# Four changes of order in an attention and two-layer feed-forward kernel

## The edit

In the first column of the second product the P3 block sum of the next unit goes from before the last lower halves to behind them. In the last product T4 and T2 are made column by column on VectorE, take_p5 goes ahead of the P3 sum, and the items of P3 and P2 are interleaved. In the first unit of the first product the last columns come in another order, with P1 of the next unit among them, and GpSimd makes that P1's lower half earlier. At the start the fourth score tile of the first pair goes behind the first weighing.

```diff
--- before.py
+++ after.py
@@ -51,7 +51,7 @@
 
     LAST = UNITS + KH
     LAST_ITEMS = [[(P1, 0), (P5, 0), (P7, 0), (P6, 0), (PA, 1), (PC, 1), (P3, 0), (P2, 0), (P4, 0), (PB, 1), (PD, 1)],
-                  [(j, part) for part in (0, 1) for j in (P1, P5, P7, P6)] + [(j, part) for j in (P3, P2, P4) for part in (0, 1)],
+                  [(j, part) for part in (0, 1) for j in (P1, P5, P7, P6)] + [(P3, 0), (P2, 0), (P3, 1), (P2, 1), (P4, 0), (P4, 1)],
                   [(j, part) for part in (0, 1) for j in (P1, P5, P7, P6)] + [(j, part) for j in (P3, P4, P2) for part in (0, 1)]]
 
 
@@ -90,7 +90,7 @@
     RAW_GV = RAW_OUT + OUT_RAW * KH
     RAW_LAST = RAW_GV + 2 * N2
 
-    pe_order = [widx(0, j) for j in (P1, P5, P7, P6, P3)] + [widx(1, j) for j in (P1, P5, P7, P6)]
+    pe_order = [widx(0, j) for j in (P1, P5, P3, P7)] + [widx(1, P1), widx(0, P6)] + [widx(1, j) for j in (P5, P7, P6)]
     pe_order += [widx(0, P2), widx(1, P3), widx(0, P4), widx(1, P2), widx(1, P4)]
     pe_order += list(range(widx(2, 0), W_OUT))
     pe_order += list(range(W_OUT, W_LAST + len(last_items)))
@@ -643,8 +643,8 @@
                 source, c = w_source(n), w_cols(n)
                 pool.tensor_tensor(w_lo[:, c], source, w_hi[:, c].bitcast(F32), ALU.subtract).then_inc(w_lo_done, 1)
 
-            def x_lo_parts(p):
-                for blk in parts_of(p):
+            def x_lo_parts(p, parts):
+                for blk in parts:
                     part = (blk, p // 4)
                     if upper_on_dve(p, blk):
                         pool.wait_ge(x_hi_done, x_dve_count[part])
@@ -670,11 +670,13 @@
                 if 0 <= p - 4 < 7:
                     weight_lo(p - 4)
                 if p > 1:
-                    x_lo_parts(p - 2)
-            x_lo_parts(PAIRS - 2)
-            for j in range(5):
+                    x_lo_parts(p - 2, parts_of(p - 2))
+            x_lo_parts(PAIRS - 2, [B22])
+            weight_lo(widx(1, P1))
+            x_lo_parts(PAIRS - 2, [T3, T2])
+            for j in range(1, 5):
                 weight_lo(widx(1, j))
-            x_lo_parts(PAIRS - 1)
+            x_lo_parts(PAIRS - 1, parts_of(PAIRS - 1))
             for n in range(widx(1, 5), widx(U1 + 1, P1)):
                 weight_lo(n)
             pool.wait_ge(squares_zeroed, 1)
@@ -1357,8 +1359,11 @@
             for f in range(9, 12):
                 h_lo(*F[f])
             h_lo(*LATE_F[:LATE])
-            s_parts(s + 1)
+            s_part(s + 1, P5)
+            s_part(s + 1, P7)
+            s_part(s + 1, P6)
             h_lo(*LATE_F[LATE:])
+            s_part(s + 1, P3)
             result_b11(0)
             result_c12(0)
             y_t1_sum(0)
@@ -1626,10 +1631,11 @@
             s_part(s + 1, P6, 1)
             z_sums(T2)
             z_lower(1, T3)
-            z_sums(T4)
-            z_lower(1, T2)
+            for c in range(KH):
+                z_sum(1, T4, c)
+                z_lo(1, T2, c)
+            take_p5(s + 1)
             s_part(s + 1, P3, 1)
-            take_p5(s + 1)
             take_p7(s + 1)
             take_p6(s + 1)
             z_lower(1, T4)
@@ -1765,11 +1771,12 @@
             for _ in range(9):
                 pe.matmul(ps[:, PV, 0:128], extra[:, 0:128], extra[:, 0:128], start=True, stop=True)
 
-            for i in ORDER:
+            for i in ORDER[:3]:
                 scores(0, i)
             pe.wait_ge(exp_done, 1)
             pe.wait_ge(v_in[0], 16)
             weigh_tile(0, 0)
+            scores(0, 2)
             scores(1, 0)
             pe.wait_ge(exp_done, 2)
             weigh_tile(0, 1)
@@ -1797,10 +1804,12 @@
             first, last_c = range(KH - 1), range(KH - 1, KH)
             for j in (P7, P6, P3, P2):
                 product(0, j, first)
-            for j in (P7, P6, P3):
+            for j in (P3, P7):
                 product(0, j, last_c)
             pe.wait_ge(x_raw_done, PAIRS)
-            for j in (P1, P5, P7, P6):
+            product(1, P1)
+            product(0, P6, last_c)
+            for j in (P5, P7, P6):
                 product(1, j)
             product(0, P2, last_c)
             product(1, P3)
```

## What the kernel has to compute

```python
scores = cap * np.tanh(scale * np.matmul(q, k.transpose(0, 1, 3, 2)) / cap)
attn = np.exp(scores - np.max(scores, axis=-1, keepdims=True))
attn = attn / (np.sum(attn, axis=-1, keepdims=True) + 1e-09)
x = np.matmul(attn, v)                       # heads side by side: 896 x 768
h = x @ w_in
x = np.maximum(0.01 * h, h) @ w_out
xn = x / np.sqrt(np.mean(x * x, axis=-1, keepdims=True) + 1e-06) * rms_g
g = xn @ w_gate
out = (g * (1.0 / (1.0 + np.exp(-g))) * (xn @ w_val)) @ w_out2
```

## Baseline

| | before |
|---|---|
| median of 3 runs | 562.02 us (561.67 to 562.61) |
| profiled execution: own time, span | 562.67 us, 560.9 us |
| PE busy | 555.1 us (99%) |
| DVE busy | 430.8 us (77%) |
| POOL busy | 320.8 us (57%) |
| ACT busy | 290.2 us (52%) |
| PE's share of the chain that ended last | 89% |

### Profiler output for the unedited kernel

One profiled execution on the slowest core, in us unless ns is written; L12 is line 12 of the kernel. 1 busy time (PEld: TensorE's weight loads), 2 busy tenths in 40 slices (PEclk: granted clock), 3 DMA queues, 4 the chain that ended last, 5 costly groups with the idle time before them and its releaser, 6 DMA issues.

```text
span 560.9 us, 7933 instructions
## 1 busy us (share of the span) xinstructions
PE 555.1 (99%) x2679; PEld 466.4 (83%) x2679; DVE 430.8 (77%) x594; ACT 290.2 (52%) x503; POOL 320.8 (57%) x282
## 2 busy tenths in 40 slices
PE   8999999999999999999999999999999999999997
PEld 5545544689999999989999999999999999998896
DVE  4359988677677799942049498999999999999953
ACT  6888889326444597432154265443434446825330
POOL 1026365388665653574284476757676896534662
PEclk9999999999999999999999999999999999999999
DMA  5254442122211112213013011112211111110421
GB/s 166 77 176 146 136 136 51 35 74 100 71 56 57 57 57 66 85 37 113 1 41 111 0 58 56 58 58 70 93 62 57 57 57 56 57 58 1 155 89 67
DMA packets 30007, 41.49 MB, mean 74 GB/s; under 512 B 17040, under 2 KB 19088, under 8 KB 29968
## 3 DMA queue, kind: packets, MB, share of 16 engines
q1 hardware_dynamic: 29824, 40.99, 23.0%
q10 hardware_dynamic: 144, 0.00, 0.0%
HBM read 38.15 MB, written 2.80 MB: 73 GB/s over the span
## 4 chain that ended last, share of the span: by engine, by line
PE 89%; DVE 4%; DMA 2%; issue 2%; ACT 1%; POOL 0%; SPq 0%; ACTq 0%; DVEq 0%
PE ps L1757 44%; PE ps L1924 12%; PE ps L1839 10%; PE ps L1690 9%; PE ps L1826 6%; PE ps L1678 3%; PE ps L1941 3%; PE ps L1696 2%; DVE act_lo L1256 2%; DMA qk_raw<-in_qk 1%; PE ps L1682 1%; ACT x_lo L786 1%; DMA sums<-x_raw 1%; DVE x_raw L1067 1%; ACT x_hi L786 0%
## 5 line engine op out<-in xcount | busy, mean ns | idle before, releaser
L644 POOL TENSOR_TENSOR w_lo<-s_sum,w_hi 128x384 fp32r<-128x384 f32 x112 | 126.8, 1146 | 83.6 <-ACT w_hi L755 83.5
L644 POOL TENSOR_TENSOR w_lo<-w_raw,w_hi 128x384 fp32r<-128x384 f32 x109 | 128.0, 1183 | 76.8 <-ACT w_hi L755 76.2
L1757 PE MATMUL ps<-x_hi,w_hi 128*128 128x448 f32 x420 | 154.3, 367 | 0.2 <-POOL x_lo L655 0.2
L1757 PE MATMUL ps<-x_hi,w_lo 128*128 128x448 f32 x420 | 153.4, 365 | 0.0
L1757 PE MATMUL ps<-x_lo,w_hi 128*128 128x448 f32 x420 | 153.3, 365 | 0.0
L755 ACT ACTIVATE w_hi<-s_sum 128x384 fp32r<-128x384 f32 x112 | 57.2, 523 | 122.1 <-DVE s_sum L1130 52.1
L1757 PEld LDWEIGHTS ps<-x_hi,w_hi 128*128 128x128 f32 x420 | 78.9, 188 | 8.1 <-POOL x_lo L655 0.9
L1757 PEld LDWEIGHTS ps<-x_hi,w_lo 128*128 128x128 f32 x420 | 78.9, 188 | 6.3
L1757 PEld LDWEIGHTS ps<-x_lo,w_hi 128*128 128x128 f32 x420 | 78.9, 188 | 6.1
L755 ACT ACTIVATE w_hi<-w_raw 128x384 fp32r<-128x384 f32 x109 | 54.9, 512 | 22.2 <-PE ps L1826 10.0
L1690 PE MATMUL ps<-probs,v_ones 128*65 128x448 f32 x144 | 56.6, 540 | 0.2 <-DVE x_raw L1067 0.2
(11 more groups left out here) (220 smaller groups left out, 1091.0 us busy)
## 6 DMA issues: line engine op xcount, KB each, us to landing
w_raw<-in_w_out SPq DMA_DIRECT2D x27, 384.0 KB, 3.2
w_raw<-in_w_in SPq DMA_DIRECT2D x16, 384.0 KB, 4.0
qk_raw<-in_qk SPq DMA_DIRECT2D x11, 480.0 KB, 4.2
w_raw<-in_w_gate SPq DMA_DIRECT2D x12, 384.0 KB, 2.9
w_raw<-in_w_val SPq DMA_DIRECT2D x12, 384.0 KB, 3.7
v_ones<-in_v SPq DMA_DIRECT2D x12, 224.0 KB, 3.2
recip_row<-recips SPq DMA_DIRECT2D x12, 224.0 KB, 3.2
out<-sq SPq DMA_DIRECT2D x6, 224.0 KB, 1.9
```

The lines of the kernel that those rows point to most:

```text
L644: pool.tensor_tensor(w_lo[:, c], source, w_hi[:, c].bitcast(F32), ALU.subtract).then_inc(w_lo_done, 1)
L1757: last = pe.matmul(ps[:, base(s) + BANK_OF[j], 0:S], w[:, w_c], x[:, xs(j, c)], start=(j in (P1, P5, P7, P6) and c == 0 and w is w_hi and ...
```

## On the chip

Change in run time: -0.22%.

| | before | changed |
|---|---|---|
| median of 20 runs | 562.53 us (561.67 to 564.68) | 561.67 us (560.37 to 562.33) |
| ratio, 95% interval | | 0.9978 (0.997 to 0.9987) |
| profiled execution: own time, span | 562.67 us, 560.9 us | 560.67 us, 558.9 us |
| PE busy | 555.1 us | 553.1 us |
| POOL busy | 320.8 us | 323.6 us |

The ratio is a gain of 1.2 us (0.0022 x 562.53), with 0.7 to 1.7 us in the interval; the two medians themselves lie 0.86 us apart. The two profiled executions lie 2.0 us apart, more than that.

The account below looks back on a forecast made before the run. The prediction took TensorE, busy 99% of the span, to bound the kernel. Its terms, 0.6 + 0.5 - 0.15 + 0.1 = about 1.1 us gained, gave 560.9 us from 562.02, range 560.1 to 561.9.

Parts of the forecast that it names:

- first term: First column of the second product: with the P3 block sum behind the late lower halves, 0.6 us gained, not 1.0.
- second term: First unit of the first product: TensorE's two waits for x_lo, about 0.1 and 0.4 us, close; 0.5 us gained.
- third term: Start: TensorE is held at 11.53 us anyway, so moving the fourth score tile gains nothing; 0.15 us lost in the sum.
- fourth term: Last product: T2 by column is ready sooner for its first column, later for its last; 0.1 us gained.

## Review

### Why the total was right while its terms were not

The forecast was 560.9 us from 562.02, a gain of 1.1 us; measured were 1.2 us (ratio 0.9978, 0.997 to 0.9987). The sum came out close because the errors in its terms cancelled, which was luck.

**The main cause is the block sum moved behind the late lower halves.** The stretch of the second product that holds it took 38.84 to 38.87 us in all four profiles with the old order and 37.63 or 37.64 us in all three with the new one: 1.21 us, as much as the whole measured gain. With that edit alone the kernel took 561.23 us against 562.17 (ratio 0.9987, 0.9972 to 1.0003); that interval holds no change as well, so the size rests on the stretch.

**The sum's first term, 0.6 us for that edit, was mis-sized; it measured 1.21 us.** The prediction named the right place, but took for granted that VectorE's halves go on sharing with GpSimd's subtractions, one operation each in turn, wherever the sum stands, so that the third half would still come late. What decides is whether VectorE pauses while GpSimd is queued. Before, the P3 sum had to wait for the P6 sum, and started 0.65 us after it instead of 0.47; GpSimd got in there, and each of the three VectorE operations behind took 1.2 to 1.4 us. Timelines of GpSimd and VectorE in the kernel before:

```profile
236.09 1.11 POOL L644 TENSOR_TENSOR w_lo<-s_sum,w_hi 128x384 fp32r<-128x384 f32 x1 [4.33 <-ACT w_hi L755]
```

```profile
235.79 0.55 DVE L1136 TENSOR_TENSOR s_sum<-s_sum,w_raw 128x384 f32<-128x384 f32 x1
236.44 1.18 DVE L1139 TENSOR_TENSOR s_sum<-w_raw,s_sum 128x384 f32<-128x384 f32 x1
237.55 1.43 DVE L1256 TENSOR_TENSOR act_lo<-g,x_hi 128x448 fp32r<-128x448 f32 x1
```

TensorE stood 0.38 and 0.62 us for the halves, and behind each gap its next matmul followed after 0.31 us instead of 0.20: together 1.21 us. In the new order the halves depend on nothing just made, VectorE runs on at 0.54 us a piece, and GpSimd's first subtraction takes 3.73 us instead of 1.11. With a wait for the P6 sum put back ahead of the halves, a pause of 0.11 us, three of the halves took 1.3 to 1.4 us again and TensorE lost 0.71 us of the 1.21. The 0.50 us that is left is close to the prediction's 0.6: its arithmetic fits a kernel with the pause. The held subtraction costs nothing, as its weights are wanted only in the next column: it ends at 238.84 us, and that column begins at 245.06 us.

The Trainium skill, page "SBUF — State Buffer", section "Who interferes with whom", says that a VectorE instruction with two inputs in SBUF contends with a GpSimd instruction that reads SBUF, that their shared port pair is an exclusive lock, and that the order of issue decides which of the two is blocked. The traces agree: both kinds here are subtractions or sums of two SBUF inputs, and beside each other VectorE's halves took 1.43 us instead of 0.61, or GpSimd's subtraction 3.73 instead of 1.11. They add that a run of VectorE operations without a pause keeps GpSimd out for all of its length.

**The second term, 0.5 us for the first unit, holds for the profile it was read from, not on average.** The prediction took the wait for x_lo, 0.1 and 0.4 us, for a fixed gap that the new order of columns closes. That wait hangs on a small store of reciprocals, which landed after 1.4 us in five profiles and 2.6 to 3.1 us in three, and on the load of the sums, which landed after 3.3 us in the profile before and after 2.1 us in the changed kernel's. In the old order the stretch took 24.65, 24.66, 25.43 and 23.94 us (mean 24.67), in the new one 24.13, 23.88, 25.31 and 24.93 (mean 24.56). The difference of 0.1 us is far below the spread of 1.5 us. The new order is no guard against a late landing: with the store late, TensorE waited 0.95 and 1.18 us in it. One reason shows in the traces: from the start of the last reciprocal to the first upper half behind it VectorE took 2.56 or 2.57 us in three profiles of the old order (1.69 in the fourth) and 3.38 or 3.39 us in three of the new (2.95 in the fourth), since GpSimd's subtraction for P1 now runs beside the second of two block sums there (1.43 or 1.44 us with the new order, 0.61 or 0.62 us with the old). With the edit alone the kernel took 561.58 us against 562.17 (ratio 0.9993, 0.9979 to 1.0007), which settles nothing of that size.

The Trainium skill, page "DMA: Bandwidth & Descriptors", section "Latency and other measured facts", puts the latency of device memory at 0.2 us on average and 2 us at high load. The store's 1.4 to 3.1 us vary by 1.7 us, which is of that size; but this core's own DMA engines were 5 or 6% busy from store to load in all eight profiles, and no run here showed a load as the reason.

**The third term, a loss of 0.15 us for the fourth score tile, came to nothing on average, and its mechanism was half right.** The prediction said that TensorE is held by the second pair's operands anyway, so that moving the tile behind the first weighing can gain nothing there and leaves TensorE idle before it. The first matmul of the first product stood at 104.75, 105.19, 104.77 and 104.78 us with the new order (mean 104.87) and at 105.21, 104.51, 104.58 and 105.14 us with the old (mean 104.86). Two cases lie behind the equal means. Where the operands landed early (VectorE began on them at 8.9 us), the old order was 0.2 to 0.7 us ahead, because TensorE then stands before the first weighing. Where they landed late (9.5 to 9.8 us), as in the profile that the prediction was read from, the old order was about 0.4 us behind (105.14 and 105.21 us against 104.78, one profile of the new order): the moved tile stands in the wait for the operands, and there was something to gain. The 0.46 us by which the two main profiles differ here is luck: the second pair's operands landed 0.7 us earlier in the changed kernel's. With that edit alone the kernel took 563.66 us against 562.17 (ratio 1.0012, 0.9991 to 1.0034).

**The fourth term, a gain of 0.1 us in the last product, had the wrong sign: the edit costs 0.18 us.** The prediction saw that the pairs add a dependence, but set its price too low. Each T2 half starts 0.73 us after its T4 sum, the six operations take 3.79 us instead of 3.21, and a wait of 0.53 us opens at T2's third column; the two gaps of 0.20 and 0.17 us close. The stretch took 52.46 to 52.51 us in four profiles with the old order (mean 52.48) and 52.63 to 52.70 us in three with the new one (mean 52.66). With T4 and T2 by block again and only VectorE's first read of PSUM (take_p5) moved ahead and the items interleaved, it took 52.16 us, 0.30 us less than before.

Put together by the means of the profiles: 1.22 + 0.11 - 0.01 - 0.18 = 1.14 us, inside the measured 0.7 to 1.7 us; the first is the block sum, by the means of four and three profiles. That the main profiles differ by 2.0 us comes from the two transfers that landed early in the second, the sums and the second pair's operands: 0.52 and 0.46 us of it stand in their stretches.

### What to carry to other kernels

Where VectorE and GpSimd both work on SBUF, look in the timeline for a pause of VectorE ahead of urgent work: an operation that needs the result just made opens it, and the partner that gets in slows what follows for as long as it has work queued; put the independent, urgent operations in one unbroken run and the dependent one behind them. A pair of dependent operations made column by column brings the first column forward and the last one back, so look at which TensorE wants most tightly. A gap that ends on a small transfer to memory and back should be looked at in several profiles before its size goes into a sum.

### What the runs showed of the hardware that was not expected

- A run of six VectorE operations with two SBUF inputs and no pause stretched one GpSimd subtraction of 128x384 to 3.73 us (3.72 and 3.73 us in two other profiles of that order); after a pause of 0.11 us the same subtraction took 1.12 us, and VectorE's next three operations took 1.3 to 1.4 us instead of 0.61.
- The store of 128x7 reciprocals to device memory landed after 1.4 us in five executions and after 2.6, 2.7 and 3.1 us in three, with the same work around it and this core's DMA engines 5 or 6% busy in all of them.
- Two VectorE operations of 128x448 of which the second waits for the end of the first started 0.73 us apart, and 0.54 us apart where it didn't wait: six of them in such pairs took 3.79 us instead of 3.21.
